# Routed expert tiles of 256 slots instead of 384 in a top-2 mixture of experts

**Profile.** The page is one execution under the profiler, slowest core; times in us unless marked ns, Lnnn a source line. Parts: engine busy times, 40 slices in busy tenths (PEclk is TensorE's granted clock), DMA queues, the critical chain, the costliest instruction groups (busy, mean ns, idle before and its releaser), DMA issues.

```text
span 2523.5 us, 40444 instructions
## 1 busy us (share of the span) xinstructions
PE 2426.4 (96%) x14404; PEld 2412.0 (96%) x14404; DVE 1042.4 (41%) x2039; ACT 648.6 (26%) x1165; POOL 502.8 (20%) x327
## 2 busy tenths in 40 slices
PE   6989999999999999999999999999957999999997
PEld 6989999999999999999999999999957999999997
DVE  8992354333333333333333333333553444444443
ACT  3441111111111111111111111112433444444442
POOL 2112101011010110110101101101343333333332
PEclk9999999999999999999999999999978999999999
DMA  5452000000000000000000000001314556555653
GB/s 137 111 149 86 0 25 25 0 25 0 25 25 0 25 25 0 25 0 25 25 0 25 25 0 25 0 25 44 38 19 138 173 153 190 147 172 165 168 173 53
DMA packets 45907, 155.54 MB, mean 62 GB/s; under 512 B 12992, under 2 KB 32320, under 8 KB 37936
## 3 DMA queue, kind: packets, MB, share of 16 engines
q1 hardware_dynamic: 29984, 127.89, 16.1%
q0 software_dynamic: 15888, 27.19, 6.1%
HBM read 130.23 MB, written 24.82 MB: 61 GB/s over the span
## 4 chain that ended last, share of the span: by engine, by line
PE 90%; DVE 6%; issue 2%; DMA 1%; ACT 1%; POOL 0%; DVEq 0%; ACTq 0%; SPq 0%; POOLq 0%
PE bank L1085 43%; PE bank L1076 43%; DVE inv L651 1%; DVE decay L645 1%; PE bank L1190 1%; DVE probs L659 1%; PE bank L994 1%; PE bank L1132 0%; DMA slots<-record,places 0%; DVE state L683 0%; PE bank L1126 0%; DVE stsum L682 0%; ACT xrow L528 0%; DVE x_lo L665 0%; DVE acc L786 0%
## 5 line engine op out<-in xcount | busy, mean ns | idle before, releaser
L1085 PE MATMUL bank<-w_hi,h_hi 128*128 128x384 f32 x2088 | 709.9, 340 | 4.1 <-DVE h_lo L747 4.1
L1085 PE MATMUL bank<-w_hi,h_lo 128*128 128x384 f32 x2088 | 700.1, 335 | 0.0
L1085 PE MATMUL bank<-w_lo,h_hi 128*128 128x384 f32 x2088 | 700.1, 335 | 0.0
L516 ACT ACTIVATE h_hi<-bank 128x384 fp32r<-128x384 f32 x512 | 251.6, 491 | 1338.2 <-PE bank L1076 1337.0
L1076 PE MATMUL bank<-x_hi,w_hi 128*128 (+1 forms) x1536 | 522.1, 340 | 0.0
L1076 PE MATMUL bank<-x_lo,w_hi 128*128 (+1 forms) x1536 | 520.5, 339 | 0.0
L1076 PE MATMUL bank<-x_hi,w_lo 128*128 (+1 forms) x1536 | 520.4, 339 | 0.0
L747 DVE SCALAR_TENSOR_TENSOR h_lo<-bank,h_hi 128x384 fp32r<-128x384 f32 x512 | 284.2, 557 | 391.4 <-ACT h_hi L516 374.9
L758 DVE SCALAR_TENSOR_TENSOR acc<-bank,route,acc 128x384 f32 (+1 forms) x336 | 186.7, 611 | 589.8 <-PE bank L1085 589.8
L1085 PEld LDWEIGHTS bank<-w_hi,h_hi 128*128 128x128 f32 x2088 | 392.5, 188 | 4.6 <-issue 4.6
L1085 PEld LDWEIGHTS bank<-w_lo,h_hi 128*128 128x128 f32 x2088 | 393.0, 188 | 0.0
(11 more groups left out here) (154 smaller groups left out, 1909.4 us busy)
## 6 DMA issues: line engine op xcount, KB each, us to landing
raw<-wts SPq DMA_DIRECT2D x62, 1536.0 KB, 6.4
qka_sb<-qka SPq DMA_DIRECT2D x48, 288.0 KB, 4.8
out_dram<-zrow SPq DMA_DIRECT2D x1, 5376.0 KB, 18.0
v_sb<-v SPq DMA_DIRECT2D x24, 192.0 KB, 2.5
x<-acc SPq DMA_DIRECT2D x8, 576.0 KB
xg<-x,slot_in POOLq DMA_INDIRECT x69, 5.1
out_dram<-ys,slot_out POOLq DMA_INDIRECT x69, 4.6
x<-zrow SPq DMA_DIRECT2D x1, 768.0 KB, 18.7
```

Of the source, the lines that this page charges most:

```text
L516: act.activation(h_hi[:, f], ps_h[f][:, 0:TW], ACT.Relu).then_inc(s_hh, 1)
L1085: mm = pe.matmul(ps_o[s][:, 0:DM], hx, w, start=(first and n == 0), stop=(last and n == 2))
```

**Old kernel.**

- span of the profiled execution: 2523.5 us
- its own time: 2525.23 us
- median of three runs: 2536.76 us
- granted TensorE clock, mean: 0.984 of full speed
- TensorE busy: 2426.4 us (96%)
- VectorE, ScalarE, GpSimd busy: 1042.4, 648.6, 502.8 us
- routed stage: first up matmul, last down matmul ends: 1907.70, 2508.6 us
- before it: last plan instruction (L912) starts: 1882.52 us
- before it: last slot scatter issued, first slot list loaded: 1885.33, 1896.23 us
- DMA: raw weights of a unit: 1536 KB, 6.4 us from issue to landing

**Reference program.**

```
logits = x @ w_gate
noisy  = logits + log1p(exp(x @ w_noise)) * noise
top2   = the two largest of the 8 noisy logits of each row
w      = softmax over these two
out[row] = sum over both choices:  w * (relu(x[row] @ w1[e]) @ w2[e])
```

**Change tried.**

`RW` = 256 takes the place of `TW` in the routed stage alone, with `RS` = 2 sub-tiles, so `TILES` becomes (6144 - 8) // 256 + 8 = 31. The up matmuls there move 256 columns (`width`), the downs go over two sub-tiles (`subs`); the dense stage keeps 384. Buffers of slots, tokens and outputs shrink accordingly.

ScalarE does the four ReLUs of a unit in a row, then the high piece of the next unit's w1, then (in one half) the next tile's tokens, then the high piece of w2. VectorE does the low piece of w2 of the unit itself first (it was made ready by ScalarE at the end of the unit before), then the four `h_lo`, then the next unit's w1, then the tokens.

Tokens of the next tile are transposed in half 0 (half 1 for tile 0), all six transposes behind the ups, through two banks (6 and 7), each of which waits for VectorE's token piece of the tile before. Before the first tile TensorE also waits for the plan.

SyncE loads the gather's slot list two tiles ahead, between the two weight loads of a tile, instead of one tile ahead before the first of them.

```diff
+RW = 256
+RS = RW // P
-TILES = (2 * N - E) // TW + E
+TILES = (2 * N - E) // RW + E
...
+        ps_turned = bank[6:8]
+        def turn_half(tile):
+            return 1 if isinstance(tile, int) and tile == 0 else 0
...
-            def prefetch(tile, p):
+            def prefetch(tile, p, last=False):
                 expert, row = expert_of(tile + 1), first_slot(tile + 1)
-                sp.wait_ge(s_gt, SUB * tile + PRIMED)
-                load_slots(row, slot_in, 1 - p, s_slot)
                 for half in range(2):
...
                         sp.wait_ge(s_wl, 2 * (2 * tile + half) + 2)
                     load_unit(expert, half)
                     if half == 0:
+                        if not last:
+                            sp.wait_ge(s_gt, RS * (tile + 1) + PRIMED)
+                            load_slots(first_slot(tile + 2), slot_in, p, s_slot)
                         sp.wait_ge(s_free, tile + 2)
                         load_slots(row, slot_out, 1 - p, s_slo)
...
+            def high_weights(n, half, step, m):
+                if m == 0:
+                    act.wait_ge(s_raw2[half], 16 * step)
+                    act.wait_ge(s_dn, FC * (n - 1) + PRIMED)
+                act.activation(split[half][m][0][:], raw2[:, half, PARTS[m]], ACT.Copy).then_inc(s_wh, 1)
...
-                    if more:
-                        rest = split_hi(n + 1, 1 - half, tile + half)
                     for f in range(FC):
                         act.wait_ge(s_ph, n * FC + f + 1)
                         act.wait_ge(s_dn, n * FC + PRIMED)
-                        act.activation(h_hi[:, f], ps_h[f][:, 0:TW], ACT.Relu).then_inc(s_rh, 1)
-                        if f == 0 and more:
-                            rest()
-                if not last:
-                    take_tokens(tile + 1, 1 - p)
+                        act.activation(h_hi[:, f, 0:RW], ps_h[f][:, 0:RW], ACT.Relu).then_inc(s_rh, 1)
+                    if more:
+                        high_weights(n + 1, 1 - half, tile + half, 0)
+                    if half == turn_half(tile) and not last:
+                        take_tokens(tile + 1, 1 - p)
+                    if more:
+                        high_weights(n + 1, 1 - half, tile + half, 1)
...
+                    if not (isinstance(tile, int) and tile == 0):
+                        low_weights(n, half, 1)
                     for f in range(FC):
                         dve.wait_ge(s_rh, n * FC + f + 1)
-                        dve.scalar_tensor_tensor(h_lo[:, f], ps_h[f][:, 0:TW], 0.0, h_hi[:, f].bitcast(FP32),
+                        dve.scalar_tensor_tensor(h_lo[:, f, 0:RW], ps_h[f][:, 0:RW], 0.0, h_hi[:, f, 0:RW].bitcast(FP32),
                                                  ALU.max, ALU.subtract).then_inc(s_rl, 1)
-                        if f < len(pieces):
-                            pieces[f]()
-                if not last:
-                    low_tokens(tile + 1, 1 - p)
+                    if not (last and half == 1) and not (isinstance(tile, int) and tile == half == 0):
+                        low_weights(n + 1, 1 - half, 0)
+                    if half == turn_half(tile) and not last:
+                        low_tokens(tile + 1, 1 - p)
...
-            def turn_gathered(tile, p, s, pair):
-                pe.wait_ge(s_gat[p], 16 * SUB * (pair + 1))
-                if gathered_in(tile, s) is ps_xg:
-                    pe.wait_ge(s_gl, SUB * tile + s + PRIMED)
-                for k in range(KD):
-                    mm = pe.transpose(gathered_in(tile, s)[:, k * P:(k + 1) * P], xg[:, p, s, k * P:(k + 1) * P], ident[:])
-                mm.then_inc(s_gt, 1)
+            def turn_gathered(tile, p, pair):
+                if isinstance(tile, int) and tile == 0:
+                    pe.wait_ge(s_plan, 1)
+                pe.wait_ge(s_gat[p], 16 * RS * (pair + 1))
+                for s in range(RS):
+                    if not isinstance(tile, int) or tile > 0:
+                        pe.wait_ge(s_gl, RS * (tile - 1) + s + 1 + PRIMED)
+                    for k in range(KD):
+                        mm = pe.transpose(ps_turned[s][:, k * P:(k + 1) * P], xg[:, p, s, k * P:(k + 1) * P],
+                                          ident[:])
+                    mm.then_inc(s_gt, 1)
...
                     for f in range(FC):
-                        up(f, *w1, lambda k: xg_hi[:, p, k], lambda k: xg_lo[:, p, k]).then_inc(s_ph, 1)
-                    if half == 1 and not last:
-                        turn_gathered(tile + 1, 1 - p, 0, (tile + 1) // 2)
+                        up(f, *w1, lambda k: xg_hi[:, p, k], lambda k: xg_lo[:, p, k], RW).then_inc(s_ph, 1)
+                    if half == turn_half(tile) and not last:
+                        turn_gathered(tile + 1, 1 - p, (tile + 1) // 2)
...
-                        down(f, *w2, half == 0 and f == 0, half == 1 and f == FC - 1).then_inc(s_dn, 1)
-                        if half == 1 and not last and f < SUB - 1:
-                            turn_gathered(tile + 1, 1 - p, f + 1, (tile + 1) // 2)
+                        down(f, *w2, half == 0 and f == 0, half == 1 and f == FC - 1, RS).then_inc(s_dn, 1)
```

More of the change, by code:

```diff
@@ L135, in recurrence_and_experts @@
         raw2 = sb("raw2", [P, 2, W1C + W2C])
-        slot_in = sb("slot_in", [P, 2, SUB, 2])
-        slot_out = sb("slot_out", [P, 2, SUB, 2])
-        xg = sb("xg", [P, 2, SUB, DM])
-        xg_hi = sb("xg_hi", [P, 2, KD, TW], FP32R)
-        xg_lo = sb("xg_lo", [P, 2, KD, TW], FP32R)
-        ys = sb("ys", [P, 2, SUB, DM])
+        slot_in = sb("slot_in", [P, 2, RS, 2])
+        slot_out = sb("slot_out", [P, 2, RS, 2])
+        xg = sb("xg", [P, 2, RS, DM])
+        xg_hi = sb("xg_hi", [P, 2, KD, RW], FP32R)
+        xg_lo = sb("xg_lo", [P, 2, KD, RW], FP32R)
+        ys = sb("ys", [P, 2, RS, DM])
         bank = [pb(f"bank{i}") for i in range(8)]
@@ L229, in recurrence_and_experts @@
         HALVES = ((0, 0), (1, HB))
-        def gathered_in(tile, s):
-            return ps_o[s] if isinstance(tile, int) and tile == 0 else ps_xg
+        ps_turned = bank[6:8]
+        assert RS == len(ps_turned)
+        def turn_half(tile):
+            return 1 if isinstance(tile, int) and tile == 0 else 0
         block = ctx.enter_context(nc.Block())
@@ L285, in load_slots @@
                 sp.dma_start(buffer[:, p].rearrange("p s w -> p (s w)"),
-                             slots[bass.ds(row, TW)].rearrange("(p s) w -> p (s w)", p=P)).then_inc(loaded[p], 16)
+                             slots[bass.ds(row, RW)].rearrange("(p s) w -> p (s w)", p=P)).then_inc(loaded[p], 16)
             def load_unit(expert, half):
@@ L433, in _ @@
             pool.wait_ge(s_slot[0], 16)
-            for s in range(SUB):
+            for s in range(RS):
                 pool.indirect_dma_start(xg[:, 0, s], None, x2,
@@ L575, in _ @@
             gap_exp(TS - 1)
-            def split_hi(n, half, step):
-                def piece(m):
-                    act.activation(split[half][m][0][:], raw2[:, half, PARTS[m]], ACT.Copy).then_inc(s_wh, 1)
-                act.wait_ge(s_raw2[half], 16 * step)
-                act.wait_ge(s_dn, FC * (n - 1) + PRIMED)
-                piece(0)
-                return lambda: piece(1)
+            def high_weights(n, half, step, m):
[3 more added lines that the diff above has]
+                act.activation(split[half][m][0][:], raw2[:, half, PARTS[m]], ACT.Copy).then_inc(s_wh, 1)
             def take_tokens(tile, p):
-                for s in range(SUB):
-                    act.wait_ge(s_gt, SUB * tile + s + 1 + PRIMED)
+                for s in range(RS):
+                    act.wait_ge(s_gt, RS * tile + s + 1 + PRIMED)
                     act.activation(xg_hi[:, p, :, s * P:(s + 1) * P],
-                                   gathered_in(tile, s)[:, 0:DM].rearrange("p (k t) -> p k t", k=KD),
+                                   ps_turned[s][:, 0:DM].rearrange("p (k t) -> p k t", k=KD),
                                    ACT.Copy).then_inc(s_gh, 1)
@@ L893, in _ @@
             steps.link(dve.tensor_copy(count[:, 0], ps_total))
-            steps.link(dve.tensor_tensor(steps_of[:, 1], count[:, 0].unsqueeze(2).to_broadcast([P, E, E]),
+            steps.link(dve.tensor_tensor(steps_of[:, 1], count[:, 0].unsqueeze(2).to_broadcast([P, E, NS]),
                                          steps_of[:, 0], ALU.is_gt))
@@ L933, in run_step @@
                     n = 2 * tile + half
-                    skip = (last and half == 1) or (isinstance(tile, int) and tile == half == 0)
-                    pieces = () if skip else split_lo(n + 1, 1 - half)
+                    if not (isinstance(tile, int) and tile == 0):
+                        low_weights(n, half, 1)
                     for f in range(FC):
                         dve.wait_ge(s_rh, n * FC + f + 1)
-                        dve.scalar_tensor_tensor(h_lo[:, f], ps_h[f][:, 0:TW], 0.0, h_hi[:, f].bitcast(FP32),
```

(17 more changed lines are left out.)

54 lines of the change are left out of this document (26 added, 28 removed).

**After the run.** Run time went down by 2.9%.

The changed kernel takes 2462.03 us (median of 4 runs, 2460.06 to 2467.12) against 2535.94: a ratio of 0.971, 95% interval 0.9699 to 0.9721. In a second batch it was 2456.34 against 2530.40, 0.9704 (0.9691 to 0.9717). So it is 74 us faster, where 62 was forecast; 2475 was predicted, and 2462 lies in the range of 2453 to 2505. Most of the routed stage went as worked out; some 16 us come from the dense stage, whose code the change leaves as it is.

What follows compares the result with a forecast made beforehand. TensorE's matmul list was taken to bound the routed stage. Stage -57.6, beginning -2.0 and end -2.3 us sum to -61.9, taking 2536.76 to 2475 us; range 2453 to 2505.

Steps and rivals of the forecast that it cites:

- The bound: Routed stage: its length is TensorE's list of matmuls, busy 600.89 of 600.90 us; forecast to shrink by 57.6 us.
- The up step: Routed up matmuls of 256 columns: t = 0.117 us each, 72 a tile, 8.42 us.
- Downs, transposes: Routed tile: 48 down matmuls at 0.1733, 8.32 us; six transposes of nine, 0.75 us.
- Rival 1: Routed ups: streaming alone sets the step, t = 0.107, 22 us more gain, 2453; chance 10%.
- Rival 3: Routed ups: weight load keeps the step at 0.1733, stage 126 us more, 2601, slower than before; chance 5%.
- Rival 2: Routed stage: weight pieces or loads late, 0.2 to 1.5 us a tile, 2481 to 2522; chance 24%.
- The cover: VectorE's w1_lo before TensorE's next unit: 0.2 us to spare in the half without transposes, 0.9 in the other.
- Transfers: Routed-stage DMA: 13.1 us of a 17.5 us tile (75%); landings lengthen, not double.
- the slack of 4.5 us: Half-1 weight load: lands at 17.6 us, wanted by ScalarE at 22.1, cover 4.5.
- The ends: Before the routed stage, one gather and three transposes less, 2.0 us; after it, one eviction and scatter issue less, 2.3.
- Profile against median: Whole kernel: the median's 11.5 us above the profiled execution carried over unchanged.

Runs made afterwards that it cites:

- e4: Changed kernel with routed ups narrowed to 256, 192, 128 and 64 columns, for measuring steps only; 2478.07 us in one run.
- e7: Changed kernel (tiles of 256) with the old order of work on ScalarE and VectorE; 2483.66 us, ratio 0.9813.
- e8: Kernel before (tiles of 384, one bank for tokens) with the new order on ScalarE and VectorE; 2613.20 us, ratio 1.0321.
- e2: Changed kernel with an unused 32-byte tensor ahead of x_hi; 2454.13 us, ratio 0.9698.
- e9: Changed kernel with 32 unused bytes ahead of xg_hi alone; 2447.41 us, ratio 0.9677.
- e3: Changed kernel once more, with no edit; 2456.34 us, ratio 0.9704.
- e12: Kernel before once more, with no edit; 2528.52 us in its one run.
- e5: Kernel before with one unused 1632-byte tensor ahead of x_hi; 2515.40 us, ratio 0.9936.

**Why the prediction was right, and where its size was off.**

**The bound.** "The stage is as long as its list of matmuls" held before and after; e4, e7 and e8 show what happens when it doesn't.

**The up step.** t = 0.117 was taken from the recurrence's 128-column pairs, between bounds of 0.107 and 0.1733. It measured 0.120 in the changed kernel, and 0.117 (4.21 / 36) in e2 and e9, where only the tensors' start differs. The alternative in the same sentence, 0.107 plus the 0.013 seen beside 384 columns, gave the 0.120. The ups cost 0.20 us a tile more than summed, 6 us in all, and the downs and transposes 0.06 less; that is most of what the stage missed, 52.2 instead of 57.6. That the recurrence's row came so close was partly luck: its matmuls are plain float32, two instructions for each product, and in e4 an up matmul of the same 128 columns has a step of 0.1125, not 0.117. By the Trainium skill ("TensorE: Matmul & The Clock Gate", "Back-to-back issue gap"), whose formula is for an isolated matmul, an estimate for 256 columns was 0.109; the traces don't bear it out at either placement.

**Downs, transposes.** The downs measured 8.35 us a tile (8.32 forecast), the transposes 0.66 (0.75).

**Rival 1** (streaming alone, 0.107) is refuted by the step itself, 0.120 or 0.117, and by e4, where no up matmul goes below 0.11 even with 64 columns. **Rival 3** (the weight load sets the step at 0.1733) was wrong on the figure, but a floor exists: 0.11 is a step that no longer depends on columns, as L974 had shown with 0.102. The step of 256 columns is just above it, so a still narrower tile would gain at most 0.01 us a matmul on its ups. **Rival 2** (weight pieces late) did not happen: 0.5 us of waits in 490. The cover was 0.4 instead of 0.2. One reason is in the rows of e7: VectorE begins h_lo at 2216.97, when w2_lo by its length ends at 2217.05, so pieces behind one another cost 0.08 less than their lengths. e7 shows the price where pieces stand in the way: 0.8 us a tile.

**Transfers.** Gathers and scatters landed 0.8 and 2.3 us later, the weight loads (6.5 us in e3) hardly; the DMA share rose to 0.68 over the stage and 0.71 from 1940 to 2430 (0.75 forecast); TensorE, ScalarE and VectorE waited for no load, so the slack of 4.5 us held. One sum of that paragraph is off: 12.0 us less 0.5 and 1.85 is 9.6, not 9.3. In the timeline SyncE issues that slot list 10.4 us after the first output eviction (2208.30 to 2218.73), and the next weight load 0.6 behind it, 11.4 us into the tile, where 11.1 was forecast.

**The ends.** Forecast -2.0 and -2.3. The end measured -3.6 and -3.7. The beginning can't be read to a microsecond, since the landing of the slots before it varies by more than that.

**What no step had.** The forecast took everything ahead of the routed stage as unchanged. It was 14.6 us shorter in e12 to e3, by the start of x_hi and x_lo. The diff does show that the plan's tables grow ahead of these tensors, and the trace of before had a hint that it might matter: dense ups at 6.36 us for 36 and routed ups at 6.26 (chain of waits), the same instruction with other tensors. The prediction used rows of the routed stage alone.

```profile
2104.99 6.26 PE bank L1076 x36
```

Without this term the medians' difference would be 57 (74 less the 17 of e5), and 61.9 was forecast. So the mechanism of the routed stage was right and its size 5 us too large; that the total came out 12 us above the forecast is an effect that the prediction didn't have, and that 2462 still lies in the range is luck for this part.

**Profile against median.** The 11.5 us between the first profile and the median of before was carried over as a constant. It isn't one: it was 2535.94 - 2525.23 = 10.7 before and 2462.03 - 2467.12 = -5.1 after. Part of it is the last dense unit, whose length went from 127 to 140 us in single executions; the rest is not explained.

**What to carry to other kernels.**

Where TensorE is busy all the time, work from the distance of two starts, and price a new shape from the nearest rows of other stages, by more than one route: here two routes gave 0.117 and 0.120, and one of them rested on an instruction of another kind. A different tile size moves every tensor allocated behind the tables that depend on it: compare a stage that you did not touch before you give the whole difference to the change, and try a shift of 32, 64 and 96 bytes, which costs one line; 96 bytes were worth 17 us here. An order of evictions was good with one set of banks and widths and bad with another; test it together with them.

**What the runs showed of the hardware.**

- Up matmuls (float32r, 128x128 stationary, 384 columns moving) take 6.36, 6.34, 6.25 or 6.24 us for 36, and those of 256 columns 4.31, 4.24 or 4.21, in kernels that differ in nothing for these matmuls but the start of the moving tensor in SBUF (steps of 32 bytes); the first down matmuls behind them change too (36 dense downs took 6.27, 6.24, 6.25 or 6.26 us). Which starts are good was not settled, nor what the cause is.
- The step of such a matmul is 0.173 to 0.177 us at 384 columns, 0.117 to 0.120 at 256, and 0.111 to 0.1125 at 192, 128 and 64, all at full clock (64 columns at the lower level: 0.21). At the end of most runs of 36 matmuls of 64 columns, with TensorE waiting for no engine, the granted clock went to its lower level. With 256 columns it was 1.00 from 1940 to 2430.
- Behind 15 of 21 waits of 2.3 us the granted clock fell too (e8): a kernel with 48.6 us of waits was 81 us slower.
